# Twelve subtractions that make the low parts of w_out and w3 move from VectorE to GpSimd, in a fused attention and expert kernel

**Trace summary.** The page is one execution under the profiler, slowest core; times in us unless marked ns, Lnnn a source line. Parts: engine busy times, 40 slices in busy tenths (PEclk is TensorE's granted clock), DMA queues, the critical chain, the costliest instruction groups (busy, mean ns, idle before and its releaser), DMA issues.

```text
span 1469.1 us, 21294 instructions
## 1 busy us (share of the span) xinstructions
PE 1413.9 (96%) x8728; PEld 1397.6 (95%) x8728; DVE 706.6 (48%) x1185; ACT 365.5 (25%) x662; POOL 496.1 (34%) x420
## 2 busy tenths in 40 slices
PE   4988899999999999999999999999999999999998
PEld 4888899999999999999999999999999999999998
DVE  7987665764323467556223276567323222222222
ACT  1121222122232312131333312221223233223321
POOL 2312334353440424262532243343434033244320
PEclk9999899999999999999999999999999999999999
DMA  6431623030211432130311162311112032123100
GB/s 172 130 82 44 196 65 103 22 100 22 76 65 39 145 114 76 46 100 23 97 44 43 39 204 64 91 44 54 44 54 87 17 113 76 44 76 97 43 1 33
DMA packets 68352, 109.65 MB, mean 75 GB/s; under 512 B 5152, under 2 KB 43168, under 8 KB 68256
## 3 DMA queue, kind: packets, MB, share of 16 engines
q1 hardware_dynamic: 68256, 108.30, 24.8%
HBM read 103.51 MB, written 4.77 MB: 74 GB/s over the span
## 4 chain that ended last, share of the span: by engine, by line
PE 80%; DVE 9%; DMA 4%; POOL 2%; issue 2%; ACT 1%; SPq 1%; POOLq 0%; DVEq 0%; ACTq 0%
PE hps L454 12%; PE hps L456 12%; PE hps L455 12%; PE acc L456 10%; PE acc L454 10%; PE acc L455 10%; PE ring L564 7%; DMA kn_sb<-k_nat 4%; PE ring L606 2%; DVE scores L840 2%; DVE qqk_sb L819 2%; DVE qqk_sb L821 2%; PE ring L602 1%; POOL w_half_lo L1002 1%; POOL qn_sb L970 1%
## 5 line engine op out<-in xcount | busy, mean ns | idle before, releaser
L1002 POOL TENSOR_TENSOR w_half_lo<-raw,w_half_hi 128x768 fp32r<-128x768 f32 x156 | 290.1, 1863 | 376.0 <-ACT w_half_hi L736 375.9
L454 PE MATMUL hps<-x_hi,w_half_hi 128*128 128x384 f32 x1152 | 400.7, 348 | 5.6 <-POOL w_half_lo L1002 3.2
L456 PE MATMUL hps<-x_hi,w_half_lo 128*128 128x384 f32 x1152 | 387.7, 337 | 0.0
L455 PE MATMUL hps<-x_lo,w_half_hi 128*128 128x384 f32 x1152 | 387.7, 337 | 0.0
L762 ACT ACTIVATE h_hi<-hps 128x384 fp32r<-128x384 f32 x256 | 126.0, 492 | 746.4 <-PE hps L456 746.4
L921 DVE SCALAR_TENSOR_TENSOR h_lo<-hps,h_hi 128x384 fp32r<-128x384 f32 x256 | 141.8, 556 | 242.3 <-ACT h_hi L762 242.3
L456 PE MATMUL acc<-h_hi,w_half_lo 128*128 128x384 f32 x768 | 256.9, 335 | 0.0
L454 PE MATMUL acc<-h_hi,w_half_hi 128*128 128x384 f32 x768 | 256.5, 334 | 0.0
L455 PE MATMUL acc<-h_lo,w_half_hi 128*128 128x384 f32 x768 | 256.5, 334 | 0.0
L454 PEld LDWEIGHTS hps<-x_hi,w_half_hi 128*128 128x128 f32 x1152 | 218.0, 189 | 9.0 <-issue 7.7
L455 PEld LDWEIGHTS hps<-x_lo,w_half_hi 128*128 128x128 f32 x1152 | 217.9, 189 | 0.0
(11 more groups left out here) (99 smaller groups left out, 1300.2 us busy)
## 6 DMA issues: line engine op xcount, KB each, us to landing
raw<-w SPq DMA_DIRECT2D x64, 768.0 KB, 4.5
raw<-m2w SPq DMA_DIRECT2D x16, 768.0 KB, 4.4
p_bc<-probs_dram SPq DMA_DIRECT2D x16, 384.0 KB, 3.7
vy_sb<-v_nat SPq DMA_DIRECT2D x4, 1152.0 KB, 10.1
qn_sb<-q_nat SPq DMA_DIRECT2D x24, 192.0 KB, 2.4
kn_sb<-k_nat SPq DMA_DIRECT2D x24, 192.0 KB, 2.6
outT<-x_acc SPq DMA_DIRECT2D x8, 576.0 KB, 3.5
f_sb<-fT SPq DMA_DIRECT2D x30, 144.0 KB, 3.0
```

The costliest lines, as they stand in the source:

```text
L454: eng.matmul(bank, l_hi, r_hi, start=start, stop=False)
L455: eng.matmul(bank, l_hi, r_lo, start=False, stop=False)
L456: return eng.matmul(bank, l_lo, r_hi, start=False, stop=stop)
L1002: pool.tensor_tensor(lo[:, cols], raw[:, cols], hi[:, cols].bitcast(F32), ALU.subtract).then_inc(w_lo_made.sem, 1)
```

**Timings so far.**

- time, median of 3 runs: 1470.7 us (1470.59 to 1471.96)
- profiled execution: 1470.88 us, span 1469.1 us
- TensorE (PE) busy: 1413.9 us, 96%
- VectorE (DVE) busy: 706.6 us, 48%
- ScalarE (ACT) busy: 365.5 us, 25%
- GpSimd (POOL) busy: 496.1 us, 34%
- DVE busy in 20-40, 40-60, 60-80, 80-100, 100-120, 120-140 us: 19.56, 19.09, 18.16, 16.79, 20.00, 14.63 us
- PE busy in the same stretches: 14.58, 17.90, 18.45, 17.32, 16.99, 19.32 us
- POOL busy in the same stretches: 6.32, 7.73, 5.71, 3.64, 3.56, 4.54 us
- chain that ended last: PE 80%, DVE 9%, DMA 4%, POOL 2%

**Computes.**

```
# attention with a gate on the state, per batch and head: 4 x 8 heads, 768 steps, width 48
for t in range(S):
    state = f[:, :, t, :, None] * state + einsum('bhd,bhe->bhde', k[:, :, t], v[:, :, t])
    y[:, :, t] = einsum('bhd,bhde->bhe', q[:, :, t], state)
x = y as (3072, 384)
# four experts, F = 1024, weighted by the normed probabilities
for e in range(4):
    out += p[:, e:e+1] * (maximum(x @ w1[e], 0) @ w2[e])
# last block
h = ((out @ w1) * (out @ w2)) @ w3        # w3: 1024 x 1024
result = h @ w_out                        # w_out: 1024 x 384
```

**Patch.** The stages `wout_split` (four times) and `w3_split` (eight times) are taken out of VectorE's program and put into GpSimd's, at the same places of the list of stages, with the same waits, operands and signals. ScalarE's casts, the loads and TensorE's program stay.

```diff
-                elif stage == "w3_split":
-                    ft, = args
-                    part = ft % 3 * F
-                    dve.wait_ge(w3_hi_made.sem, w3_hi_made.at(ft))
-                    dve.tensor_tensor(wr[1][1][:, part:part + F], raw[:, part:part + F],
-                                      wr[1][0][:, part:part + F].bitcast(F32), ALU.subtract).then_inc(w3_split_done.sem, 1)
...
-                elif stage == "wout_split":
-                    piece, = args
-                    cols = slice(piece * SPLIT_W, (piece + 1) * SPLIT_W)
-                    dve.wait_ge(wout_hi_made.sem, wout_hi_made.at(piece))
-                    dve.tensor_tensor(wr[0][1][:, cols], raw[:, cols], wr[0][0][:, cols].bitcast(F32),
-                                      ALU.subtract).then_inc(wout_split_done.sem, 1)
...
+                elif stage == "w3_split":
+                    ft, = args
+                    part = ft % 3 * F
+                    pool.wait_ge(w3_hi_made.sem, w3_hi_made.at(ft))
+                    pool.tensor_tensor(wr[1][1][:, part:part + F], raw[:, part:part + F],
+                                      wr[1][0][:, part:part + F].bitcast(F32), ALU.subtract).then_inc(w3_split_done.sem, 1)
+                elif stage == "wout_split":
+                    piece, = args
+                    cols = slice(piece * SPLIT_W, (piece + 1) * SPLIT_W)
+                    pool.wait_ge(wout_hi_made.sem, wout_hi_made.at(piece))
+                    pool.tensor_tensor(wr[0][1][:, cols], raw[:, cols], wr[0][0][:, cols].bitcast(F32),
+                                      ALU.subtract).then_inc(wout_split_done.sem, 1)
```

**Outcome.** The edit cost 0.75% of the run time.

The changed kernel takes 1481.47 us, median of 4 runs (1480.5 to 1484.06), against 1470.64 us beside it: a ratio of 1.0075, 95% interval 1.0058 to 1.0093. That is 10.8 us slower. The profiled execution took 1484.06 us, the slowest of the four, with a span of 1482.0 us; places in its trace are read with that in mind.

The account below looks back on a forecast made before the run. VectorE was taken to bound 20 to 60 and 100 to 120 us, TensorE the end behind 150. About 2 us for w_out plus some 0.3 for each of five w3 parts gave 3.5 us slower: 1473.8 us, range 1469.0 to 1479.0.

Parts of the forecast that it names:

- the two engines do not run this work side by side: VectorE's scaling, 0.98 us alone, took 2.16 us when begun 0.21 us into a 1.55 us GpSimd operation.
- GpSimd would take 1.83 and about 2.4 us: GpSimd's time per subtraction: 1.83 us for 768 columns, about 2.4 us for w3's 1024; 27 us together.
- 5 to 6 us could be won at no price: About half of VectorE's 13.7 us relief stands on the chain that ended last; 5 to 6 us if GpSimd's copies cost nothing.
- About 2 us for w_out near 30 us: Loss of about 2 us, as w_out's pieces stand between the scaling of pair 1 and level 3.
- Some 0.3 us for each of five w3 parts in tight stretches: Loss of some 0.3 us for each of the five or so w3 parts where VectorE is tightest.
- The rest hides behind TensorE: Beyond the w_out and tight-stretch w3 losses, summed to 3.5 us, the rest was to be hidden behind TensorE.
- the stretches of 20 to 60 and 100 to 120 us: Stretches with VectorE the tightest engine: almost without a gap from 20 to 60 us, all of 100 to 120 us.
- The strongest way to the other side: Subtractions fall mostly under predicated copies, which GpSimd seems not to hold up; VectorE keeps about 3 us relief: 1467.5 us; faster 0.14.

**Why the prediction was right in its direction and wrong in its size.**

The prediction's sum was 3.5 us slower; its time, 1473.8 us, is only 3.1 above 1470.7, and its range went up to 1479. Measured were 10.8 us slower, 1481.47 us.

The main cause: GpSimd's subtractions read SBUF, and while they run VectorE's instructions with two SBUF inputs stand. With the twelve subtractions replaced by fills that hold GpSimd even longer but read nothing, the kernel took 1468.25 us instead of 1481.47, and VectorE was busy for 693.4 us instead of 706.7: 13 us of time, and 13 us of held instructions, go with the reading alone. Which of the holds end as lost time is shown for a part of them only, as said below. (The Trainium skill, "SBUF — State Buffer", section "Who interferes with whom", has this as an exclusive lock between a GpSimd instruction that reads SBUF and a VectorE instruction with two SBUF inputs; the traces agree: the same scaling took 1.75 us beside fills, 5.86 beside reads.)

Point by point:

- That the two engines do not run this work side by side, read from one scaling of 2.16 us in place of 0.98: right, and the reason for the right direction.
- That GpSimd would take 1.83 and about 2.4 us: right, 1.81 and 2.37.
- That 5 to 6 us could be won at no price: too small. With the subtractions cut to 8 columns the kernel took 1462 to 1463 us, 8 to 9 us less than before.
- About 2 us for w_out near 30 us: right in size at the place, 1.6 us by the trace. With w_out alone on GpSimd the kernel took 1472.74 us against 1471.21, which is not told apart from no change. That a waiting VectorE would stand through three GpSimd instructions (4.1 us of hold) was not foreseen, but little of it lasted.
- Some 0.3 us for each of five w3 parts in tight stretches, 1.5 us for all eight parts: too small by far. With w3 alone on GpSimd the kernel took 1482.87 us, 11.7 more than beside it. Parts 4 to 7, moved alone, gave 1474.59 us, 3.2 more. That leaves about 8 us for parts 0 to 3, if the two halves add up.
- "The rest hides behind TensorE": this is the step that failed. It priced the parts outside the stretches of 20 to 60 and 100 to 120 us at nothing, among them parts 2 and 3, at 67 and 77 us, because TensorE is busy there for 18 of 20 us. But what TensorE works on there waits in turn for VectorE. With part 3 alone put back on VectorE the kernel took 1476.98 us in place of 1481.47: a part priced at nothing cost 4.5 us. By the traces, part 3 on GpSimd held four state updates for 1.2 us, TensorE stood for 1.3 us before an output that needs them, and in that execution its clock was then at the lower level until 91 us. When six idle matmuls filled the standstill the clock stayed full, and the work behind was late by 4.3 us instead of 7.4. How much of the 4.5 us is the clock's is not settled: with part 0 put back the same 1.3 us standstill was followed by a full clock in the trace, and the kernel took 1480.5 us all the same; with the six idle matmuls it took 1479.68 us.
- Parts 0 and 1, at 50 and 57 us, lie in a tight stretch and had about 0.3 us each. Putting part 0 back gave 1480.5 us, 1 us less, within the scatter. Parts 1 and 2 were not put back alone; in the trace of the changed kernel the lateness grows by 1.2 us beside part 1 and by 1.0 us beside part 2.

The sum, as the runs give it: taking the subtractions off VectorE is worth 8.8 us (1471.1 to 1462.3, order and waits on GpSimd kept); a GpSimd held by them costs 5.4 to 5.9 us (1467.7 and 1468.3 with fills); its reads cost a further 13.2 to 13.8 us. That leaves about 10.4 us of loss.

The strongest way to the other side, that the subtractions would fall under the predicated copies, failed because product and subtraction together are longer than the copies: 0.83 and 2.40 us against 1.89 at 108 us.

Still open is when TensorE's clock falls behind a standstill. The traced execution of the changed kernel was the slowest of its four; its span is 12.9 us longer than before, 9.1 us of it by 316 us and 12.1 by 324. Between them TensorE stands for 2.3 us, as it does in the kernel before, and here the granted clock is 0.50 in the 4 us behind, in the kernel before 1.00. With parts 4 to 7 alone moved it is the same: 1.5 us late ahead of that standstill, 3.05 us behind it. Thirteen kernels were traced, and all have that standstill; in six the clock stayed full behind it, in seven it fell to between 0.50 and 0.61, among them the kernel with VectorE's subtractions cut to 8 columns. What decides it no run shows, so differences of 1 to 3 us between two of these kernels may be luck of the clock. The main cause does not rest on it.

**What to carry to other kernels.**

Before two-input work moves from VectorE to GpSimd, set the durations of VectorE's two-input instructions against GpSimd's running ones in the trace. If they stretch today, the moved work will hold VectorE. Here the twelve subtractions ran for 26 us on GpSimd in place of 13.6 on VectorE, and VectorE's other instructions became 14 us longer, so the move relieved nothing. A busy TensorE is no cover for such holds when its work waits in turn for the held engine: price each moved instruction by what stands behind it. And look for standstills of TensorE: a short one can be followed by its lower clock and so cost more than its length, in one execution and not in another.

**What the runs showed of the hardware that was not expected.**

- A waiting engine is not always served between two instructions of the other. The scaling at 26.13 us stood through three GpSimd instructions without a gap (5.86 us); at 55.6 us, between two other GpSimd instructions, VectorE got in: its scaling ended at 56.46 us, and GpSimd's product of 6 columns, begun at 55.61, took 0.92 us in place of 0.21. What decides this stays open.
- An operation of VectorE with one tensor input of 24 columns and a constant was held too: 2.78 us in place of 0.18, beside three GpSimd instructions in a row that read SBUF. (The Trainium skill, the same page and section, lists tensor_scalar among the instructions that can take the shared pair; the trace agrees.) The predicated copies and a reduction were not held: 0.54 us for the reduction at 34.18 us, inside a GpSimd subtraction that began at 33.74.
- Fills of GpSimd held nothing of the two-input kind: 1.75 us for the scaling at 26.59 us, beside fills from 26.29 to 27.84. With them VectorE was busy for 692.6 us (two fills) and 693.4 us (three), with the subtractions cut to 8 columns for 692.5 us.
- The same standstill of TensorE is followed by a lower clock in one execution and not in another: 2.3 us between 304 and 328 us, then a granted clock of 1.00 over 4 us in six traces and of 0.50 to 0.61 in seven; 1.3 us near 81 us, then a fall to 0.50 within 3 us in the changed kernel and 1.00 with part 0 put back.
